# The w_out products of the last four pairs of tiles as seven block products, with GpSimd making the low parts of w_out's operands

## The edit

The w_out product of a block becomes seven block products too, of 8 contraction steps each (56 steps), run after all eight hidden pairs of the block, with nothing interleaved. Their activation operands are sums of the stored activations, their w_out operands are blocks of w_out (256 columns wide) or differences of such blocks.

- The differences of w_out's blocks are made by GpSimd during attention (16 rounds of four 128x256 subtractions), and go to DRAM and come back from there.
- Every operand entry (two steps' w_out blocks, 128x512) is loaded, its high part made by ScalarE and its low part by GpSimd, in all 28 entries of a block.
- GpSimd also makes the sums of activations, one of 128x480 or 128x512 a step: S1 between the w_in products, S2 in steps 0 to 7, S4 in steps 16 to 23, S3 in steps 24 to 31. The next block's two sums of x (128x1024 each) stand at step 8 in its order.
- In block 0 a step is 6 matmuls of 480 moving columns with w_out as the stationary operand. In blocks 1 to 3 it is 12 matmuls of 256 moving columns, with the activations stationary.
- Within the w_in products the order and the banks change: partial results accumulate in PSUM, which takes over additions that VectorE made, with two more copies by ScalarE. The rows of w_in have two raw buffers instead of one.
- The next block's x is loaded after the block's w_in products are done.

```diff
-PRODUCTS = ((A11, B11, 0), (S2, T2, 2), (S1, T1, 1), (S4, B22, 3), (A12, B21, 0), (S3, T3, 2), (A22, T4, 3))
+PRODUCTS = ((A11, B11, 0), (S1, T1, 1), (S2, T2, 0), (S4, B22, 1), (S3, T3, 0), (A12, B21, 2), (A22, T4, 0))
...
+OUT_PRODUCTS = ((G_EVEN_2ND, 1, W_B11, 0), (G_ODD_2ND, 1, W_B21, 1), (G_EVEN_2ND, 1, W_T2, 0), (G_EVEN_1ST, 2, W_T1, 1),
+                (G_EVEN_1ST, 0, W_T3, 0), (G_ODD_2ND, 0, W_B22, 1), (G_ODD_1ST, 1, W_T4, 0))
+O_A11B11, O_A12B21, O_S2T2, O_S1T1, O_S3T3, O_S4B22, O_A22T4 = range(7)
+KTS = NF // 2
+OUT_STEPS = 7 * KTS
+ENTRIES = OUT_STEPS // 2
+AHEAD = 3
...
+            def load_t(n):
+                s2, e = divmod(n, ENTRIES)
...
+                if n >= RING:
+                    sp.wait_ge(out_step_done, 2 * (n - RING + 1))
+                if e in (2, 3):
+                    sp.wait_ge(product_done, 7 * PAIRS * (s2 + 1))
...
@@ gpsimd
-            def split_w_out2_lo(k):
-                hi, lo = ring(k)
-                pool.wait_ge(w_out2_hi_done, k + 1)
-                nc.gpsimd.tensor_tensor(lo, w_out_raw(k), hi.bitcast(F32), ALU.subtract).then_inc(w_out2_now_ready, 1)
...
+            def sum_g_s2(s2, kt):
+                w = width(s2)
+                s1, a11 = g_place(G_EVEN_1ST, kt)[:, 0:w], g_place(G_EVEN_2ND, kt)[:, 0:w]
+                pool.wait_ge(s_ready, OUT_STEPS * s2 + KTS * O_A11B11 + kt + 1)
+                pool.wait_ge(g_s1_summed, KTS * s2 + kt + 1)
+                nc.gpsimd.tensor_tensor(a11, s1, a11, ALU.subtract).then_inc(g_s2_summed, 1)
...
+            def split_t_lo(n):
+                pool.wait_ge(t_hi_done, n + 1)
+                nc.gpsimd.tensor_tensor(t_parts(n)[1], t_raw(n), t_parts(n)[0].bitcast(F32), ALU.subtract
+                                        ).then_inc(t_pool_ready, 1)
...
             for s2 in range(BLOCKS):
                 for r in range(PAIRS):
                     q = PAIRS * s2 + r
...
+                    if r:
+                        sum_g_s1(q - 1)
+                    if q + 2 < PAIRS * BLOCKS:
+                        sum_rows(q + 2)
+                split_t_lo(ENTRIES * s2)
+                split_t_lo(ENTRIES * s2 + 1)
+                sum_g_s1(PAIRS * s2 + PAIRS - 1)
+                for m in range(OUT_STEPS):
+                    j, kt = divmod(m, KTS)
+                    if j == O_A11B11:
+                        sum_g_s2(s2, kt)
+                    if m == KTS and s2 + 1 < BLOCKS:
+                        sum_x2(s2 + 1)
+                    if j == O_S2T2:
+                        sum_g_s4(s2, kt)
+                    if j == O_S1T1:
+                        sum_g_s3(s2, kt)
+                    if m % 2 == 0 and m >= 4:
+                        split_t_lo(ENTRIES * s2 + m // 2)
@@ tensor
+            def out_product(s2, j):
...
+                for kt in range(KTS):
+                    n = OUT_STEPS * s2 + KTS * j + kt
+                    if kt % 2 == 0:
+                        pe.wait_ge(*t_done(n // 2))
+                    pe.wait_ge(s_ready, n + 1)
...
+                    if s2 == 0:
+                        for c in range(2):
+                            piece = slice(c * P, (c + 1) * P)
+                            for i, (t, g) in enumerate(((th, sh), (th, sl), (tl, sh))):
+                                last = nc.tensor.matmul(banks[c][:, 0:w], t[:, piece], g, start=first and i == 0, stop=final and i == 2,
+                                                        skip_group_check=True)
+                    else:
+                        for c in range(4):
+                            piece, cols = slice(c * P, (c + 1) * P), slice(c % 2 * HALF, (c % 2 + 1) * HALF)
+                            for i, (g, t) in enumerate(((sh, th), (sh, tl), (sl, th))):
+                                last = nc.tensor.matmul(banks[c // 2][:, cols], g[:, piece], t,
+                                                        start=first and i == 0 and c % 2 == 0, stop=final and i == 2,
+                                                        skip_group_check=True)
+                    last.then_inc(out_step_done, 1)
...
@@ scalar
+                for m in range(AHEAD, OUT_STEPS):
+                    split_s_hi(s2, m)
+                    if m % 2 == 0 and m >= 4:
+                        split_t_hi(ENTRIES * s2 + m // 2)
```

More of the change, by code:

```diff
@@ new lines, in rows_raw_three, with rows_four, rows_three @@
+        def rows_raw_three(q):
+            return raw_area(8192 + 4 * HALF if q % 2 == 0 else 14080, 3 * HALF)
+        def rows_four(q, low):
+            return rows_parts(q, low)[:, 0:4 * HALF].rearrange("p (a c) -> p a c", a=2)
+        def rows_three(q, low):
+            return rows_parts(q, low)[:, 4 * HALF:7 * HALF]
+        more_g = area(9984, 2048).rearrange("p (a b t) -> p a b t", a=2, b=2)
+        kept_a11b11, kept_s1t1, u2 = (raw_area(12032 + i * TMAX, TMAX) for i in range(3))
+        sums_raw = raw_area(13952, 1024)
@@ L400, in bass_chunked_attention_two_ffn @@
         c21_gated = sem("c21_gated")
+        g_s1_summed = sem("g_s1_summed")
+        g_s2_summed = sem("g_s2_summed")
+        g_s3_summed = sem("g_s3_summed")
+        g_s4_summed = sem("g_s4_summed")
+        s_hi_done = sem("s_hi_done")
+        s_ready = sem("s_ready")
+        out_step_done = sem("out_step_done")
+        t_loaded = [sem(f"t_loaded{i}") for i in range(RING)]
+        t_hi_done = sem("t_hi_done")
+        t_pool_ready = sem("t_pool_ready")
+        out_a11b11_kept = sem("out_a11b11_kept")
+        out_u2_kept = sem("out_u2_kept")
+        out_s1t1_kept = sem("out_s1t1_kept")
+        out_c11_ready = sem("out_c11_ready")
+        out_c22_ready = sem("out_c22_ready")
+        out_c12_ready = sem("out_c12_ready")
+        out_c21_ready = sem("out_c21_ready")
+        out_stored = [sem("out_stored0"), sem("out_stored1")]
         block = ctx.enter_context(nc.Block())
@@ L544, in load_x2 @@
             def load_x2(i):
[L545 to L548, removed]
+                sp.wait_ge(product_done, 7 * PAIRS * i)
+                w = width(i)
+                first, last = start_of(M0 + 2 * i), start_of(M0 + 2 * i) + 2 * w
@@ L550, in store_result @@
+                if last > start_of(M0):
+                    for stored in out_stored:
+                        sp.wait_ge(stored, 16 * 2)
+                sp.wait_ge(result_stored, 16 * M0)
+                for t, k, half in ((T1, 0, 0), (B22, 2, 0), (B11, 0, 1), (B21, 2, 1)):
+                    sp.dma_start(raw_of(i, t), x2_view[:, k:k + 2, first + half * w:first + (half + 1) * w]
+                                 ).then_inc(x2_in_loaded, 16)
             def store_result(mm):
-                for copied in result_copied[0:pieces_of(mm)]:
+                for copied in result_copied:
@@ L613, in _ @@
                     pair = PAIRS * s2 + r
[L614 to L617, removed]
+                    if s2 == 0 and r == 1:
+                        store_result(M0 - 1)
                     if pair + 2 < PAIRS * BLOCKS:
                         load_rows(pair + 2)
[L620 to L631, removed]
+                    if r == PAIRS - 2:
+                        load_t(ENTRIES * s2)
+                        load_t(ENTRIES * s2 + 1)
+                load_t(ENTRIES * s2 + 2)
+                load_t(ENTRIES * s2 + 3)
+                if s2 + 1 < BLOCKS:
+                    load_x2(s2 + 1)
+                for e in range(RING, ENTRIES):
+                    load_t(ENTRIES * s2 + e)
+                    if e == 12:
+                        store_out(s2, out_c11_ready, 1, 0, 0)
+                    if e == 24:
+                        store_out(s2, out_c22_ready, 0, 1, 1)
+                store_out(s2, out_c12_ready, 1, 1, 0)
+                store_out(s2, out_c21_ready, 0, 0, 1)
+            for stored in out_stored:
+                sp.wait_ge(stored, 16 * 2 * BLOCKS)
         @block.gpsimd
@@ L669, in sum_rows, with sum_w_out @@
                 nc.gpsimd.tensor_tensor(raw(S4), raw(A12), raw(S2), ALU.subtract).then_inc(rows_summed, 1)
+            def sum_w_out(r, i):
+                b11, b12, b21, b22 = (sums_raw[:, a * HALF:(a + 1) * HALF] for a in range(4))
+                pool.wait_ge(sums_raw_loaded, 16 * (r + 1))
+                if i:
+                    pool.wait_ge(sums_made, 4 * r + i)
+                to, one, other = ((b11, b12, b11), (b12, b22, b12), (b22, b22, b11), (b21, b21, b22))[i]
+                nc.gpsimd.tensor_tensor(to, one, other, ALU.subtract).then_inc(sums_made, 1)
@@ L888, in second_piece @@
                 n = size_of(mm)
-                k = step - NF * M0
                 if c == 0:
                     pe.wait_ge(g_ready, step + 1)
-                    if mm >= M0:
-                        pe.wait_ge(*w_out2_parts_made(k))
-                    else:
-                        pe.wait_ge(w_out_ready, f + 1)
-                hi, lo = ring(k) if mm >= M0 else (wout_hi(f), wout_lo(f))
```

(41 more changed lines are left out.)

664 lines of the change are left out of this document (391 added, 273 removed).

## The program it belongs to

```python
x = chunked_attention(q, k, v, mem_k, mem_v)      # 3072 tokens x 512
h = x @ w_in                                      # w_in 512 x 2048, w_out 2048 x 512
g = s * (relu(h) * relu(h)) + b                   # first feed-forward
x = g @ w_out                                     # x is now 3072 x 512
h = x @ w_in2
g = h * (1.0 / (1.0 + exp(-1.702 * h)))           # second feed-forward
out = g @ w_out2
```

## Baseline

| what | before |
|---|---|
| time, median of 3 runs | 1171.09 us (1170.78 to 1171.61) |
| span of the profiled execution | 1168.5 us (its page gives no other time of it) |
| PE busy | 1160.8 us (99%), 6026 matmuls |
| PEld busy (weight loads) | 1015.7 us (87%), 6026 |
| VectorE busy | 905.7 us (78%) |
| ScalarE busy | 667.2 us (57%) |
| GpSimd busy | 351.6 us (30%), 356 instructions |
| granted TensorE clock | 9 in each of the 40 slices (0.9 or more) |
| chain that ended last | PE 97%, ACT 1%, POOL 1%, DVE 1% |

### Its profile

One profiled execution on the slowest core, in us unless ns is written; L12 is line 12 of the kernel. 1 busy time (PEld: TensorE's weight loads), 2 busy tenths in 40 slices (PEclk: granted clock), 3 DMA queues, 4 the chain that ended last, 5 costly groups with the idle time before them and its releaser, 6 DMA issues.

```text
span 1168.5 us, 19044 instructions
## 1 busy us (share of the span) xinstructions
PE 1160.8 (99%) x6026; PEld 1015.7 (87%) x6026; DVE 905.7 (78%) x2261; ACT 667.2 (57%) x1787; POOL 351.6 (30%) x356
## 2 busy tenths in 40 slices
PE   8999999999999999999999999999999999999998
PEld 5999999999988888888888888888888888888887
DVE  7788877878887887668898777878577888677663
ACT  6787767766766765344456554447344555444452
POOL 4654111111111111324642134640246421244300
PEclk9999999999999999999999999999999999999999
DMA  8764222322332240113333334224233234222231
GB/s 152 167 150 85 64 48 58 78 57 51 76 59 64 51 122 13 36 55 111 122 100 124 100 106 144 68 76 135 80 101 119 85 103 129 86 68 73 73 117 63
DMA packets 167688, 104.25 MB, mean 89 GB/s; under 512 B 99495, under 2 KB 144039, under 8 KB 167591
## 3 DMA queue, kind: packets, MB, share of 16 engines
q1 hardware_dynamic: 166368, 102.82, 32.6%
q10 hardware_dynamic: 1223, 0.23, 0.1%
HBM read 89.26 MB, written 13.76 MB: 88 GB/s over the span
## 4 chain that ended last, share of the span: by engine, by line
PE 97%; ACT 1%; POOL 1%; DVE 1%; issue 0%; POOLq 0%; DVEq 0%
PE psum L949 26%; PE psum L908 22%; PE psum L906 22%; PE psum L881 15%; PE psum L826 3%; PE psum L849 3%; PE psum L837 2%; PE psum L814 1%; PE psum L813 1%; PE psum L750 1%; PE psum L785 0%; ACT arena L1055 0%; ACT arena_raw L1061 0%; PE psum L775 0%; PE psum L798 0%
## 5 line engine op out<-in xcount | busy, mean ns | idle before, releaser
L949 PE MATMUL psum<-weights 128*128 128x512 f32 (+1 forms) x1344 | 337.6, 386 | 0.0
L949 PEld LDWEIGHTS psum<-weights 128*128 128x128 f32 x1344 | 252.2, 188 | 49.2
L908 PE MATMUL psum<-g_hi,weights 128*128 128x384 f32 (+1 forms) x768 | 223.4, 363 | 0.0
L881 PE MATMUL psum<-arena,weights 128*128 128x384 f32 (+1 forms) x960 | 215.7, 360 | 0.0
L1484 DVE TENSOR_TENSOR arena_raw<-psum,arena_raw 128x512 f32<-128x512 f32 (+1 forms) x160 | 109.0, 681 | 84.4 <-PE psum L949 82.6
L881 PEld LDWEIGHTS psum<-arena,weights 128*128 128x128 f32 x960 | 166.4, 188 | 8.8 <-DVE ffn L1441 0.2
L693 POOL TENSOR_TENSOR arena_raw<-arena_raw,small 96x256 f32<-96x256 f32 x96 | 58.6, 610 | 301.2 <-DVE small L1399 301.2
L908 PEld LDWEIGHTS psum<-g_hi,weights 128*128 128x128 f32 x768 | 139.3, 188 | 8.8
L908 PE MATMUL psum<-g_lo,weights 128*128 128x384 f32 (+1 forms) x384 | 138.2, 360 | 0.0
L663 POOL TENSOR_TENSOR arena_raw<-arena_raw 128x256 f32<-128x256 f32 x32 | 30.1, 939 | 306.9 <-DMA arena_raw<-in_moe_w_in_dram 189.3
L906 PE MATMUL psum<-weights,g_hi 128*128 128x512 f32 x384 | 118.2, 389 | 0.0
(11 more groups left out here) (128 smaller groups left out, 2117.1 us busy)
## 6 DMA issues: line engine op xcount, KB each, us to landing
arena_raw<-in_moe_w_out_dram SPq DMA_DIRECT2D x128, 256.0 KB, 4.0
arena_raw<-in_moe_w_in_dram SPq DMA_DIRECT2D x64, 256.0 KB, 3.1
arena_raw<-in_k_dram SPq DMA_DIRECT2D x31, 240.0 KB
arena_raw<-in_v_dram SPq DMA_DIRECT2D x30, 240.0 KB
arena_raw<-x_scratch SPq DMA_DIRECT2D x3, 2048.0 KB, 10.1
arena_raw<-in_q_dram SPq DMA_DIRECT2D x31, 192.0 KB
out_dram<-result SPq DMA_DIRECT2D x5, 1024.0 KB, 5.1
result<-in_moe_w_in_dram SPq DMA_DIRECT2D x16, 256.0 KB, 4.1
```

Source lines behind the costliest of these rows:

```text
L881: last = nc.tensor.matmul(dst, w[:, kt * P:(kt + 1) * P], x, start=(kt + i == 0), stop=(kt == KT - 1 and i == 2))
L908: last = nc.tensor.matmul(acc[c][:, 0:n], w[:, piece], g, start=start, stop=stop)
L949: last = nc.tensor.matmul(bank_of[bank][:, 0:width(i)], w[:, k * P:(k + 1) * P], x[:, k, :], start=(k + t == 0), stop=(k == 1 and t == 2))
```

## A guess before measuring

TensorE was taken to bound the four blocks, with GpSimd landing on the path in the new steps. 1171 - 27 saved + 72 behind GpSimd + 2 for copies = 1218, taken as 1214 us; range 1186 to 1240 us.

## Measured

The kernel now needs 9.6% more time.

| | before | after |
|---|---|---|
| time, median | 1171.09 us | 1283.45 us (1281.26 to 1287.08) |
| ratio to the kernel before | 1 | 1.0962, 95% interval 1.0945 to 1.098 |
| span of the profiled execution | 1168.5 us | 1285.3 us |

The forecast was 1214 us, slower, between 1186 and 1240 us. The direction was right, the size was not: 43 us were forecast and 112 us were measured.

A forecast was written before the change was run, and what follows sets the result against it.

The forecast's parts named there:

- fewer matmul columns on TensorE: All four blocks: 10 us saved in block 0 and 17 us in blocks 1 to 3, together 27 us.
- w_out stages behind GpSimd at its own pace: w_out products: GpSimd lands on the path; blocks 0 to 2 lose 19 to 22 us each, block 3 13: about 72.
- tighter copies: Between the w_in products, tighter copies cost perhaps 2 us.
- The saving: TensorE in the four blocks: 256-column matmuls 0.12 us apart and fewer 480-column ones in block 0 save 27 us together.
- The path through GpSimd: w_out steps 0 to 31: GpSimd's sums and low parts outlast TensorE's matmuls, about 72 us lost over four blocks.
- steps 16 to 31: w_out products: GpSimd needs 34 us against TensorE's 23, less some 2.5 us of lead: 8 us lost.
- before step 8: w_out steps 0 to 7: GpSimd needs about 23 us against 11.4 us on TensorE: 11 us lost.
- the price of one GpSimd operation: New w_out steps: one 128x512 subtraction takes GpSimd 1.3 to 1.45 us.
- the sentence that VectorE keeps up: New w_out steps: VectorE and ScalarE keep up, so no time was added for them.
- the forecast's 6: Before step 8, GpSimd's two sums of x take about 6 us.
- GpSimd's room after step 32: w_out products after step 32: GpSimd has room, which gives nothing back.

## Review

### Why the prediction had the direction right and the size wrong

The change made the kernel slower, from 1171.09 to 1283.45 us, because in the w_out stages TensorE waits for the sums and low parts that stand in GpSimd's order, and because GpSimd's and VectorE's operations on SBUF draw each other out there. With VectorE's low parts of the activations cut to 8 columns, and GpSimd's work untouched, the kernel took 1225.81 us ("VectorE nearly silent" below). So 58 us of the 112 came from what VectorE did beside GpSimd: most of it is the hold-up, since GpSimd's operations there became 49 us shorter in all, and some is TensorE's waiting for VectorE itself (14.4 us in the kernel after). The rest is GpSimd's order and amount of work, less the saving on TensorE.

| term | forecast, us | measured, us |
|---|---|---|
| fewer matmul columns on TensorE | -27 | -27, as the matmuls' spacing gives it |
| w_out stages behind GpSimd at its own pace | +72 | +76 |
| VectorE's operations beside GpSimd's | 0 | +59 |
| w_in stages | +2 for tighter copies | +8, one late load of rows; the other three stages ran at the old pace |
| attention stage | 0 | +2 |

The measured terms are of profiled executions, which lie 117 us apart, while the medians lie 112 us apart. They add up to 118.

- **The saving was sized rightly.** It was worked out from matmuls of 256 columns starting 0.12 us apart. 169 of them started in 20 us of the kernel after, 0.118 us each. With the activations' sums left out the last block's 672 took 81.9 us, 0.122 us each. At the forecast spacing the seven products of the four blocks need 314.6 us, an estimate, and every block's w_in stage but the first ran at its old pace.
- **The path through GpSimd was found rightly.** The forecast had step 8 behind the sums of activations and of x in GpSimd's order, and steps 16 to 31 at two sums and a low part per two steps. TensorE waited there, and at step 4 on the way: in block 1 4.6 us at step 4, 4.2 us at step 8 and 1.3 to 3.3 us at each even step from 18 to 30. With VectorE nearly silent the four w_out stages took 390.4 us against 314.6 us of matmuls, a loss of 75.8 us; 72 us were forecast. The agreement holds part by part, as the next table shows, so it is hardly luck.

| lost per block, us (blocks 0 to 2; block 3) | forecast | VectorE nearly silent | kernel after |
|---|---|---|---|
| before step 8 | 11; 5 | 9.1 to 9.7; 6.5 | 13.3 to 13.8; 8.5 |
| steps 16 to 31 | 8; 8 | 9.7 to 11.2; 4.7 | 18.6 to 20.3; 12.3 |
| all other steps | 0; 0 | 1.6 to 2.5; 0.2 | 3.9 to 6.4; 0.2 |

The 5 us are the 13 us forecast for block 3 less the 8 of steps 16 to 31.

- **The step that failed is the price of one GpSimd operation, and with it the sentence that VectorE keeps up.** The forecast took 1.3 to 1.45 us per 512 columns, from stages in which GpSimd worked in short bursts, and counted VectorE's time apart from it. In steps 0 to 7 and 16 to 31 of the new stages both read two operands from SBUF most of the time. A GpSimd sum then took 1.72 us and a VectorE subtraction beside it 1.71 us; apart they took 1.28 us and 0.60 us, from start to start. Two sums and a low part, forecast at 4.2 us per two steps, took 5.3 to 5.5 us between steps 18 and 30 of blocks 0 to 2, and 4.1 to 4.3 us with VectorE nearly silent. Before step 8 the miss is smaller, partly by luck: the two sums of x took 5.1 us and not the forecast's 6. The w_out stages lost 134.7 us instead of 75.8. The profile before had a trace of it: GpSimd's low parts of 512 columns ranged from 1274 to 1757 ns, and VectorE's operations of 1024 columns from 1.22 us to a mean of 1.50 us in the blocks. Of GpSimd's 64 low parts the 38 that no VectorE subtraction of SBUF operands overlapped have a median of 1.30 us, the 14 that one overlapped for 0.4 to 0.9 us a median of 1.65 us. The forecast took the spread's median as the price and did not ask for its cause.
- **Not the clock.** TensorE's granted clock was one half (1.2 of 2.4 GHz) in or right after each of its waits of 2.3 to 5.7 us in the blocks, some 80 us in all, and the mean fell to 0.969. Dummy matmuls ahead of the waits brought it to 0.992, and the time was 1282.43 us, against 1283.45: where TensorE waits for GpSimd anyway, a slower matmul only uses up the wait. It was worth 3.2 us at most in any block.
- **A second, small term was missed.** In block 0 the rows of w_in for the fourth pair were queued behind a store of 960 KB. ScalarE waited for them, a copy that TensorE needed stood behind them in ScalarE's order, and TensorE waited 5.7 us in the w_in stage. In the kernel in which VectorE makes low parts and sums that stage took 86.8 us, and with the load issued ahead of the store 79.0 us.

The Trainium skill, SBUF — State Buffer, "Who interferes with whom", has the rule: "A DVE instruction with two SBUF inputs contends with a GpSimd instruction that reads SBUF". By that rule the trace agrees: 1.72 us for GpSimd's sum beside VectorE's low parts, 1.28 us without them. The page says that the second one is blocked until the first has finished; here one pair took 1.71 us, less than the 1.28 + 0.60 us of the two one after the other, so some of the two seems to have overlapped.

Handing the work to GpSimd cost VectorE more than it took off it. A 512-column subtraction costs VectorE 0.60 us if it makes it itself; if GpSimd makes it while VectorE has one of its own to do, that one takes 1.71 us instead of 0.60, 1.1 us more. With low parts and sums both on VectorE the kernel took 1193.42 us, although that engine then had the most work of all, and with the rest of GpSimd's work in the w_out stages moved there too, the order of it spread and the loads moved 1168.9 us, ratio 0.9983 (0.9974 to 0.9992). The seven products save 27 us of TensorE, and in that kernel its w_out stages still lost 25 us behind VectorE's work; what stays open is whether parts made ahead during attention would free VectorE, which was not tried. With the parts stored in one block and loaded in the next two, those two took 83.6 and 81.7 us, but the block with the stores took 119.3 us and the kernel 1202.98 us.

The Trainium skill, GPSIMD Engine Reference, "Engine selection", puts a two-input elementwise operation at about twice VectorE's time on GpSimd; the trace has 1.28 against 0.60 us.

### What to carry to other kernels

Before work is moved to GpSimd, look at what VectorE does in the same microseconds: if both take two operands from SBUF, price a pair of operations from a stretch where both are busy (1.71 us here), not each engine by its own busy time. When one instruction form has durations in two or three clusters in the profile, ask which neighbour is active in the slow ones before using the median. And work that others wait for in order has to be spread as the consumer uses it up: here GpSimd's room after step 32 gave nothing back for the waits before it.

### What the runs showed of the hardware that was not expected

- GpSimd's and VectorE's 512-column operations on two SBUF operands ran as 1.71 us pairs for both; silencing one brought the other from 1.716 to 1.277 us at the median.
- Raising TensorE's mean clock from 0.969 to 0.992 changed a time of 1283 us by 1 us, since what the low clock cost was mostly waited out.
- 51 more operations on VectorE in one stage added 3.4 us to its busy time (68.3 to 71.7), when 50 operations left GpSimd (51 to 1).
- Matmuls of 256 columns with a 128x128 weight load each ran 0.12 us apart, 169 in 20 us, where 512 columns took 0.227 us: halving the columns per load cost under 0.01 us a matmul.
